# Moving the first quarter's weight splits to later tiles and behind the last routing, and folding two steps of the key norm into ScalarE's square root

## The diff under test

One splits table replaces the constant offset: tiles 15 to 23 split weights 0 to 8, and weights 9 to 15 are split on both engines after the tile loop (on VectorE after the last routing and the gate, ahead of the first copies of w1). The root is taken of a quarter of the square sum plus 1e-36, and VectorE's step that halved the root and added 1e-30 is gone. One memset is added at the start.

```diff
-        SPLIT = 7
+        SPLIT = {NT - 9 + i: [i] for i in range(9)}
+        REST = range(9, NP)
...
# ScalarE
                 if what == "root":
+                    if t == 0:
+                        act.wait_ge(zero_ok, 6)
                     act.wait_ge(ss_ok, t + 1)
-                    need(act, chain, 4 * (t - 1))
-                    nc.scalar.activation(nrm[:, t % 2, 1, :], nrm[:, t % 2, 0, :], ACT.Sqrt).then_inc(rt_ok, 1)
+                    need(act, chain, 3 * (t - 1))
+                    nc.scalar.activation(nrm[:, t % 2, 1, :], nrm[:, t % 2, 0, :], ACT.Sqrt, bias=tiny[:, 0:1], scale=0.25).then_inc(rt_ok, 1)
...
-                if what == "split" and SPLIT <= t < SPLIT + NP:
-                    split_high(0, t - SPLIT)
+                if what == "split":
+                    for i in SPLIT.get(t, []):
+                        split_high(0, i)
...
             act.wait_ge(routed, NR * (NC - 1) + HOT)
             nc.scalar.activation(expd, below, ACT.Exp).then_inc(exp_ok, 1)
+            for i in REST:
+                split_high(0, i)
...
# VectorE
+            nc.vector.memset(tiny, 1e-36).then_inc(zero_ok, 1)
...
-                    ss, rt, a, c, d, n, rn = (nrm[:, t % 2, x, :] for x in range(7))
+                    ss, a, c, d, n, _, rn = (nrm[:, t % 2, x, :] for x in range(7))
                     dve.wait_ge(rt_ok, t + 1)
-                    nc.vector.tensor_scalar(a, rt, 0.5, 1e-30, ALU.mult, ALU.add).then_inc(chain, 1)
-                    dve.wait_ge(chain, 4 * t + 1)
                     nc.vector.reciprocal(c, a).then_inc(chain, 1)
...
-                if what == "split" and SPLIT <= t < SPLIT + NP:
-                    split_low(0, t - SPLIT)
+                if what == "split":
+                    for i in SPLIT.get(t, []):
+                        split_low(0, i)
...
+            for i in REST:
+                split_low(0, i)
             dve.wait_ge(eid_ok, 1)
             copy_w1(0)
             copy_w1(1)
```

More of the change, by code:

```diff
@@ L224, in delta_moe_kernel @@
         negup = words(P)
+        tiny = words(1)
         ynat = words(DM)
@@ L1032, in _ @@
             nc.vector.memset(sblk[:, :, :, :], 0.0).then_inc(zero_ok, 1)
+            nc.vector.memset(tiny, 1e-36).then_inc(zero_ok, 1)
             dve.wait_ge(cst_in, 32)
             nc.vector.tensor_scalar(negup, upper, -1.0, None, ALU.mult).then_inc(zero_ok, 1)
-            dve.wait_ge(zero_ok, 5)
+            dve.wait_ge(zero_ok, 6)
             nc.vector.memset(ones32, 1.0).then_inc(zero_ok, 1)
@@ L1045, in step @@
                     dve.wait_ge(sq_ok, t + 1)
-                    need(dve, chain, 4 * (t - 1))
+                    need(dve, chain, 3 * (t - 1))
                     need(dve, rt_ok, t - 1)
@@ L1051, in step @@
                 if what == "norm":
-                    ss, rt, a, c, d, n, rn = (nrm[:, t % 2, x, :] for x in range(7))
+                    ss, a, c, d, n, _, rn = (nrm[:, t % 2, x, :] for x in range(7))
                     dve.wait_ge(rt_ok, t + 1)
-                    nc.vector.tensor_scalar(a, rt, 0.5, 1e-30, ALU.mult, ALU.add).then_inc(chain, 1)
-                    dve.wait_ge(chain, 4 * t + 1)
                     nc.vector.reciprocal(c, a).then_inc(chain, 1)
-                    dve.wait_ge(chain, 4 * t + 2)
+                    dve.wait_ge(chain, 3 * t + 1)
                     nc.vector.scalar_tensor_tensor(d, ss, 0.25, c, ALU.mult, ALU.mult).then_inc(chain, 1)
-                    dve.wait_ge(chain, 4 * t + 3)
+                    dve.wait_ge(chain, 3 * t + 2)
                     nc.vector.scalar_tensor_tensor(n, d, 1e-6, a, ALU.add, ALU.add).then_inc(chain, 1)
-                    dve.wait_ge(chain, 4 * t + 4)
+                    dve.wait_ge(chain, 3 * t + 3)
                     need(dve, kn_ok, t - 1)
                     nc.vector.reciprocal(rn, n).then_inc(rn_ok, 1)
-                if what == "split" and SPLIT <= t < SPLIT + NP:
-                    split_low(0, t - SPLIT)
+                if what == "split":
+                    for i in SPLIT.get(t, []):
+                        split_low(0, i)
                 if what == "scale rows":
@@ L1380, in _ @@
             pe.wait_ge(const_ok, 6)
-            pe.wait_ge(zero_ok, 5)
+            pe.wait_ge(zero_ok, 6)
             def step(what, t):
@@ L1528, in step @@
                     if t in SUMMED:
-                        pe.wait_ge(zero_ok, 6)
+                        pe.wait_ge(zero_ok, 7)
                         sum_squares(0, SUMMED[t])
```

## The computation

```python
# attention
k_n = k / (np.linalg.norm(k, axis=-1, keepdims=True) + 1e-06)
for t in range(S):
    y[:, :, t] = np.einsum('bhd,bhde->bhe', q[:, :, t], state)
    v_old = np.einsum('bhde,bhd->bhe', state, kt)
    state = state + bt[:, :, :, None] * np.einsum('bhd,bhe->bhde', kt, vt - v_old)
# experts, for each e on its tokens: D = 384, F = 1024
h = np.maximum(x[mask] @ w1[e], 0.0)
out[mask] = gate_w[mask, None] * (h @ w2[e])
# dense block
h = np.maximum(np.maximum(x @ w1, x @ w2), x @ w3)
return h @ w_out
```

## Baseline

| what | value |
| --- | --- |
| time, median of 3 runs (lowest to highest) | 1035.54 us (1035.27 to 1040.17) |
| time of the profiled execution, its span | 1041.44 us, 1039.6 us |
| busy over the span: TensorE, VectorE, ScalarE, GpSimd | 87%, 65%, 46%, 27% |
| VectorE, a split's low half (L1160): number in the program, first start | 128, 228.6 us |
| ScalarE, a split's high half of the first quarter (L798): median, first to last start | 602 ns, 217.8 to 437.6 us |
| tiles finished (one L1142 a tile) in 88 to 228, 228 to 334, 348 to 438 us | 8, 7, 7 |
| chain of waits in 234 to 334 us: VectorE L1098, L1160, L1059 | 10.6%, 8.6%, 3.6% |
| the same in 100 to 220 us: the SP queue's L648 and L629, GpSimd's L718 and L715 | 10.4%, 7.5%, 7.0%, 6.8% |
| the same in 340 to 430 us: GpSimd's L718 and L715, the SP queue's L648 | 8.9%, 8.6%, 6.2% |

### One profiled run, no edit

The page is one execution under the profiler, slowest core; times in us unless marked ns, Lnnn a source line. Parts: engine busy times, 40 slices in busy tenths (PEclk is TensorE's granted clock), DMA queues, the critical chain, the costliest instruction groups (busy, mean ns, idle before and its releaser), DMA issues.

```text
span 1039.6 us, 29225 instructions
## 1 busy us (share of the span) xinstructions
PE 904.9 (87%) x10418; PEld 672.7 (65%) x10418; DVE 680.5 (65%) x1651; ACT 482.7 (46%) x1080; POOL 277.8 (27%) x677
## 2 busy tenths in 40 slices
PE   3238889889887988829899999998999999999998
PEld 2238878878787887828777777776645454545544
DVE  5436797989889887747897988965752434233222
ACT  3124556666666654515854837634632222323212
POOL 2644345775757764410000000001101010100000
PEclk9998998999999999959999999999999999999999
DMA  6466566555443434039626638377501010101000
GB/s 162 76 175 179 118 182 128 132 134 103 118 88 61 100 84 108 33 115 305 243 93 201 246 121 265 148 216 266 208 5 61 1 61 1 61 8 53 15 16 30
DMA packets 214805, 122.69 MB, mean 118 GB/s; under 512 B 161648, under 2 KB 199536, under 8 KB 214672
## 3 DMA queue, kind: packets, MB, share of 16 engines
q1 hardware_dynamic: 136368, 68.41, 22.9%
q10 hardware_dynamic: 75232, 43.07, 15.3%
q0 software_dynamic: 3072, 9.44, 2.8%
HBM read 69.63 MB, written 26.87 MB: 93 GB/s over the span
## 4 chain that ended last, share of the span: by engine, by line
PE 48%; DVE 17%; issue 8%; POOL 8%; SPq 6%; DMA 5%; DVEq 4%; ACT 3%; ACTq 0%; another core or an unknown queue 0%; POOLq 0%
PE psum L1657 20%; PE psum L1676 7%; DVE arena L1160 3%; PE psum L1592 3%; SPq L648 3%; DMA arena<-blocks 3%; DVE arena L1241 3%; POOL arena L718 3%; POOL arena L715 3%; PE psum L1605 2%; SPq L629 2%; DVE arena L1253 2%; DVE arena L1231 2%; DVEq L1246 2%; PE psum L1411 2%
## 5 line engine op out<-in xcount | busy, mean ns | idle before, releaser
L1657 PE MATMUL psum<-arena 128*128 128x512 f16 x972 | 212.4, 379 | 0.4 <-DVE arena L1304 0.4
L1657 PEld LDWEIGHTS psum<-arena 128*128 128x128 f16 x972 | 95.0, 98 | 112.5 <-DVE arena L1304 0.8
L1592 PE MATMUL psum<-arena 128*128 128x128 f16 x2232 | 147.2, 221 | 9.9 <-DVE arena L1241 3.8
L1592 PEld LDWEIGHTS psum<-arena 128*128 128x128 f16 x2232 | 133.7, 99 | 30.0 <-DVE arena L1241 8.9
L1605 PE MATMUL psum<-arena 128*128 x744 | 142.1, 327 | 5.3 <-DVE arena L1231 3.7
L777 POOL DMA_INDIRECT arena<-y_sorted,arena x24 | 22.7, 947 | 459.7 <-PE psum L1592 286.3
L1350 DVE SCALAR_TENSOR_TENSOR arena<-psum,arena 128x512 f32<-128x512 f32 x36 | 27.0, 751 | 141.7 <-PE psum L1657 141.7
L842 ACT ACTIVATE arena<-psum 128x256 f16<-128x256 f32 x144 | 52.2, 379 | 104.8 <-PE psum L1437 104.1
L1605 PEld LDWEIGHTS psum<-arena 128*128 128x128 f16 x744 | 68.5, 98 | 38.9 <-issue 8.3
L965 ACT ACTIVATE arena<-psum 128x256 f16<-128x256 f32 x124 | 47.2, 380 | 91.0 <-PE psum L1592 88.7
L1160 DVE SCALAR_TENSOR_TENSOR arena<-arena 128x384 f16<-128x384 f32 x128 | 76.9, 642 | 3.6 <-ACT arena L801 3.4
(11 more groups left out here) (232 smaller groups left out, 1829.9 us busy)
## 6 DMA issues: line engine op xcount, KB each, us to landing
arena<-arena SPq DMA_DIRECT2D x62, 384.0 KB, 3.4
arena<-in_moe_w_dram ACTq DMA_DIRECT2D x57, 384.0 KB, 4.1
arena<-inverses SPq DMA_DIRECT2D x24, 512.0 KB, 5.5
arena<-in_moe_w_dram SPq DMA_DIRECT2D x16, 384.0 KB, 4.4
y_sorted<-arena ACTq DMA_DIRECT2D x31, 192.0 KB, 3.6
x_sorted<-arena SPq DMA_DIRECT2D x7, 768.0 KB, 5.5
arena<-in_k_dram SPq DMA_DIRECT2D x24, 192.0 KB, 3.3
arena<-in_v_dram ACTq DMA_DIRECT2D x24, 192.0 KB, 3.4
```

Of the source, the lines that this page charges most:

```text
L1592: last = nc.tensor.matmul(psum[:, n % 2, fc * P:fc * P + P], w1[:, at:at + P], xT16[:, s, y, kc * P:kc * P + P], start=(i == 0), stop=(i = ...
L1657: last = nc.tensor.matmul(psum[:, 2 + 3 * (f % 2) + m, :], up_weight(w, m, kc, f), x16[:, par, kc, x, :], start=(i == 0), stop=(i == len(t ...
```

## Forecast, written ahead of the run

VectorE was taken to set the pace from 228 to 334 us as far as any engine does. From 1035.5 us, 8 us gained (7 stage, 1 norm) and 3 us hand-over cost gave 1030.5 us, range 1024.5 to 1036.5 us.

## Measured

The kernel now needs 0.67% less time.

| | median | lowest to highest | runs |
| --- | --- | --- | --- |
| kernel before | 1033.12 us | 1027.65 to 1040.17 us | 20 |
| changed kernel | 1025.81 us | 1022.64 to 1030.41 us | 20 |

The ratio is 0.9933 with a 95% interval of 0.9912 to 0.9954: faster by 4.8 to 9.1 us. The forecast was 1030.5 us with a range of 1024.5 to 1036.5 us, from a time before of 1035.5 us. The profiled execution of the kernel before took 1041.4 us, 8 us over its median; the changed kernel's took 1028.8 us, 3 us over. So the two profiles differ by 12.6 us where the medians differ by 7.3 us, and a single stage must be compared over more than one profile. The range held; the time is near its lower end.

A forecast was written before the change was run, and what follows sets the result against it.

The forecast's parts named there:

- VectorE sets the pace in that stage: From 228 to 334 us, with VectorE 92% and TensorE 83% busy, VectorE sets the pace as far as any engine does.
- Half of what the chain shows comes back: 7 us: In the eight tiles that lose their splits, half of the waits on the split and norm lines was expected back, 7 us.
- the chain's 12% of 100 us: Chain of waits in 234 to 334 us: 8.6% over the split's line and 3.6% over the key norm's third step.
- 15.1 us a tile: Time per tile read for the seven tiles passing from 228 to 334 us.
- TensorE's 12.6 us a tile: TensorE's own work per tile in that stage, said to leave room at 15.1 us a tile.
- 2 x 798 ns and 642 ns: A split's two halves and the norm's first step, leaving the eight tiles: up to 2.1 us a tile, 17 us in all.
- its first step, 642 ns a tile: Key norm's first step on VectorE, counted among what leaves the eight tiles; much of it was said to be waiting.
- 1 us more for the other tiles: Gain expected from the norm's change in the tiles outside the eight: 1 us.
- 167 ns: Time the prediction gave for the norm's other steps of the same shape, against 642 ns for the first.
- The hand-over costs 3 us: From the last routing to the first columns: about 2 us on the scatter's path and about 1 us behind the splits.
- the row of seven behind the routing: Seven splits in VectorE's gap, about 1.35 us each, 9.4 us; with the copies, ending about 1 us after columns could be ready.
- The scatter's delay: The ninth tile split, between the last routing's two parts, holds up the copy of the counts: about 2 us before the last scatter.

## Looking back

### Why the prediction was right, and where its terms were off

**The main cause.** The kernel is faster because VectorE's half of the weight splits has left the tiles 7 to 14, where VectorE sets the pace. Those tiles (by VectorE's update of a tile, from tile 7 to tile 15) take 127.2 and 131.8 us in two profiles of the kernel before and 118.6 us in the changed one. With two VectorE instructions of a split's size put back into each of these tiles of the changed kernel, on constants and waiting for nobody, they take 128.8 us and the kernel 1033.6 us, 1.0008 of the time before (0.9978 to 1.0037): the gain is gone. With the norm put back and the splits left in their new places it takes 1026.1 us, against 1025.8 us for the whole change. With seven splits behind the routing but the other nine in the tiles 7 to 15 it takes 1032.7 us: to have fewer splits in the loop does not help by itself. What stays open is how much of the price goes by way of GpSimd: beside the added instructions it was busy for 2.8 us more over seven tiles, where the stage grew by 10.1 us.

**"VectorE sets the pace in that stage" held.** The prediction read it from a 92% busy VectorE beside an 83% busy TensorE and from the split's share of the chain of waits. Afterwards TensorE was 92% busy over the same products, and the chain had gone over to GpSimd's solve and the block exchange. It is the run with VectorE's instructions put back that shows it, and not the chain: with the norm's change alone GpSimd's solve leads the chain in these tiles (18.4%, the split's line 3.0%), and yet moving the splits away from there still shortened the stage from 126.7 to 118.6 us.

**"Half of what the chain shows comes back: 7 us" was too small.** It is the mis-sized term. The stage gave 8.6 us against the quicker and 13.1 us against the slower profile of the kernel before. The prediction halved the chain's 12% of 100 us because TensorE's waits on ScalarE and GpSimd would stay. But of the 11.0 us of VectorE work put back into this stage 10.1 us showed, so almost all of the splits' VectorE time was on the path. The 12% were not the right measure either: they included the norm's third step, which stays in the changed kernel.

Three readings under that term were off. The window of 106 us, cut between updates, was divided by the seven updates in it, 15.1 us a tile; from update to update it was 131.8 / 8 = 16.5 us. TensorE's 12.6 us a tile came from the same division; over seven whole tiles it was 97.0 / 7 = 13.9 us, so the room above it, 2.6 us a tile where the prediction had 2.5, was about right. That window holds seven splits, not eight. And 2 x 798 ns and 642 ns are 2.2 us a tile, not 2.1.

**The norm was given a part that it did not have.** The prediction counted its first step, 642 ns a tile in that stage, among what leaves the path, and 1 us more for the other tiles. With the splits moved, the norm's change is worth nothing measurable (1025.8 against 1026.1 us). By itself, with the splits in their old places, it gave 1029.5 us, a ratio of 0.9958 (0.9927 to 0.9989), and no profile shows in which stage. So the two parts do not add up. VectorE's norm steps in 228 to 328 us of the changed kernel, and what two of them ran beside (start, us):

```profile
L1067 DVE SCALAR_TENSOR_TENSOR arena<-arena 128x8 f32<-128x8 f32 x6 | 3.1, 517 | 0.2
L1065 DVE SCALAR_TENSOR_TENSOR arena<-arena 128x8 f32<-128x8 f32 x6 | 1.9, 324 | 0.2
```

```profile
286.37 0.67 DVE L1065 SCALAR_TENSOR_TENSOR arena<-arena 128x8 f32<-128x8 f32 x1
286.97 0.73 POOL L748 TENSOR_TENSOR arena<-arena 128x256 f16<-128x256 f32 x1
287.07 0.65 DVE L1067 SCALAR_TENSOR_TENSOR arena<-arena 128x8 f32<-128x8 f32 x1
```

The prediction took 167 ns for what the shape costs in the norm's other steps. That was the fourth step; the third, of the same shape, took 592 ns in the same window, so the waiting sat in two steps. Where it sits depends on the timing: the step before the final reciprocal takes 517 ns now, but it also took 365 ns in the second profile of the kernel before and 558 ns with the splits moved and the norm as it was. The norm's three steps that are not reciprocals together took 1.14 us a tile there and the two that are left 0.77 us in the changed kernel, 0.37 us of VectorE's time a tile, and the stage is 118.6 us in both. That fits a VectorE which no longer sets the pace once the splits are gone (86% busy, TensorE 92%); it is an argument from the runs with and without each part, and what the norm alone gains isn't located.

**"The hand-over costs 3 us" held in size, not in its parts.** The way from the last tile's update to the first hidden product takes 28.9 us, against 25.9 and 24.9 us in two profiles of the kernel before: 3 to 4 us. The prediction gave 2 us of it to the split that now stands between the last routing's first and second part, since it holds up the scatter, and 1 us to the row of seven behind the routing. (Another split stood between the two parts already; the 1.1 us between them were its own.) With the row of seven and no split between the parts it takes 27.3 us, so the row costs 1.4 to 2.4 us, and with two splits between the parts besides it takes 28.9 us. With one of these two moved to the row, eight behind the routing, the time is 28.90 us again: what counts is the sum of VectorE's work ahead of the first columns, 1.43 us a split in the row (1.35 us was estimated), wherever it stands. The scatter's delay is hidden: in the changed kernel TensorE had turned the second slot's columns and then waited 2.1 us for VectorE, and 3.15 us in the run with eight behind.

**The splits in the late tiles are free there.** The prediction had said nothing of these tiles. Seven of the nine splits run between the updates 15 and 23, and the stretch takes 104.8 us; with only two there it takes 106.0 us. The other two run behind the last update and are part of the hand-over. Before, with eight splits in the stretch, it took 107.2 us. One of the eight, tile 14's, ran right behind update 15, and the way from there to update 16 went from 14.9 and 16.9 us in the two profiles to 14.2 us; the rest of the 2.4 us has no cause shown.

**The sum.** 8 us gained and 3 us lost were forecast, 5 us net from 1035.5 us; measured were 7.3 us net from 1033.1 us (4.8 to 9.1 us by the interval). Of the 4.7 us by which the forecast time was too high, 2.4 us are that starting value, a median of three runs. The rest came out close because misses offset one another: 7 us for the stage was too little, 1 us for the norm too much, nothing for the late tiles too little. The mechanism was right and the small net miss is in part luck. By the profiles it is 8.6 to 13.1 us in tiles 7 to 15 and about 2.4 us in tiles 15 to 23, less 3 to 4 us at the hand-over, so 7 to 12.5 us; the lower end of it agrees with the medians. Behind the first hidden product, where the code is the same, the profiles took 568.6 to 577.2 us, a spread larger than the whole gain, so the sum over the stages of one pair of profiles can't be set against the medians more closely than that. Where between 127.2 and 131.8 us the kernel before mostly lies isn't settled by two profiles, one 8.3 us above its median and one 5.0 us below that of its group of runs.

### What to carry to other kernels

Work that fills in for idle time has to stand in the stage where its engine isn't the one that sets the pace: the same nine splits made the kernel 7 us slower in the tiles 7 to 15 than in the tiles 15 to 23, and a stretch with 6 us of idle time behind them took a row of seven, 9.7 us long, at the price of 1.4 to 2.4 us. A share of the chain of waits says where to look and not what a move is worth: here the split's share was 8%, 7% and 3% in three profiles of kernels with the splits in the same places. To learn whether an engine's time or a hand-over costs, put instructions of the same size back on constant inputs. In a pipelined loop, look up where an instruction of a tile really runs before counting it into a stage. And when one profile of a kernel is 8 us above its median, take a second before pricing a stage with it.

### What the runs showed that I had not expected

A VectorE instruction on 128 x 8 elements can take 1.12 us in place of 0.17 us. VectorE's and GpSimd's timelines of the kernel before:

```profile
263.27 1.47 POOL L734 TENSOR_TENSOR arena<-arena 128x512 f16<-128x512 f32 x1
263.65 1.12 DVE L1055 TENSOR_SCALAR arena<-arena 128x8 f32<-128x8 f32 x1
...
264.80 0.20 DVE L1057 RECIPROCAL arena<-arena 128x8 f32<-128x8 f32 x1
```

It ends at 264.77 us, 0.03 us after GpSimd's instruction (264.74 us); in the changed kernel's rows above, L1067 ends at 287.72 us and GpSimd's L748 at 287.70 us. That VectorE was held by GpSimd's instruction is read from these ends. The Trainium skill, page "SBUF — State Buffer", section "SBUF: two separate sides", says that VectorE and GpSimd hold a shared pair of ports exclusively, for a whole instruction, when VectorE's has two inputs in SBUF (against one of GpSimd's that reads SBUF) or runs in a two-port mode, and that the loser blocks fully. The trace agrees with it in these rows: 128 x 8 elements took 1.12 us, and the wait ended with the other engine's instruction. No run here took GpSimd's work away.

GpSimd's scatter shows the other side of it, perhaps. In the changed kernel, where the splits run beside it, GpSimd's timeline has:

```profile
437.10 0.96 POOL L766 DMA_INDIRECT x_sorted<-arena  x1 [0.30 <-issue]
438.36 1.42 POOL L766 DMA_INDIRECT x_sorted<-arena  x1 [0.30 <-issue]
440.09 1.12 POOL L766 DMA_INDIRECT x_sorted<-arena  x1 [0.30 <-issue]
```

In the kernel before all four took 0.96 or 0.97 us. It is 0.6 us in all, and off the path here: the columns that hang on the scatter were turned 2.1 us before VectorE was done.
